# Zero-padded small products and a rearranged first pair of heads in a hashed-attention and two-expert-stage kernel

### What is the reference?

```python
q_bits = (einsum('bhsd,dk->bhsk', q, proj) > 0)       # 6 bits each; k_bits likewise
mask = q_bucket[:, :, :, None] == k_bucket[:, :, None, :]
scores = np.where(mask, scale * q @ k.T, -1e9)
attn = exp(scores - max); attn = attn / (sum(attn) + 1e-9)
x = attn @ v                                          # 2 x 8 heads, 768 tokens, head size 64
h = max(x @ w1, x @ w2, x @ w3); x = h @ w_out        # 1536 x 512, 768 wide
g = elu(x @ w_in); out = g @ w_out2                   # 2048 wide
```

### Which lines change?

- `ones`, `total`, `empty` and `row_max` have 128 rows or columns in place of 12 or 14, filled so that the result is the same. The transpose of the maxima and the sum of v then use 128 columns of weights, and the product of `total` and `empty` is 128 rows deep.
- The second head's part of the first q and k loads and two of the four projection loads are issued by ScalarE.
- TensorE begins with ten transposes of the identity, whose result nobody reads.
- `proj_lo` is computed by GpSimd; the memsets for the third and fourth head's operands come behind it.
- `set_totals` stands at the start of VectorE's program.
- For the first pair, the copies of the high parts wait for `hi_done` and not for `lo_done`; L247's copies come ahead of the bits' copies; and VectorE writes the first head's bits straight into its operand (`first_bits`), so only the second head's bits are copied.
- The first head's maxima go to six PSUM banks in turn.
- The second pair's k transposes, `high` and `low` move from slot -1 to slot 0.

```diff
-        ones = sb("ones", [P, ROWS])
+        ones = sb("ones", [P, P])
...
-        total = sb("total", [ROWS + 2, 2, 2 * D], FP32R)
-        empty = sb("empty", [ROWS + 2, 2, S], FP32R)
+        total = sb("total", [P, 2, 2 * D], FP32R)
+        empty = sb("empty", [P, 2, S], FP32R)
...
-        row_max = sb("row_max", [P, 2, 2, T])
+        row_max = sb("row_max", [P, 2, P])
...
+        first_mx = [banks[:, (RING + i) % 6, :] for i in range(6)]
...
-        mt_ps = mx_ps[0][0:ROWS, HALF:HALF + P]
-        sum_ps = mx_ps[1][0:ROWS, HALF:HALF + D]
+        mt_all = mx_ps[0][:, HALF:HALF + P]
+        mt_ps = mt_all[0:ROWS, :]
+        sum_all = mx_ps[1][:, HALF:HALF + D]
+        sum_ps = sum_all[0:ROWS, :]
...
-            load_qk(0, 0, 0)
+            load_qk(0, 0, 0, heads=(0,))
             sp.wait_ge(consts, 1)
-            for quad in range(4):
+            for quad in range(2):
...
-                    sp.wait_ge(lo_done, split)
+                    if s.off == FIRST_SLOT + 1:
+                        sp.wait_ge(hi_done, 2)
+                    else:
+                        sp.wait_ge(lo_done, split)
                     heads = [(s.off + 2 + a) % GROUP for a in range(2)]
                     for a, slot in enumerate(heads):
                         sp.dma_start(operands[slot][0:D, 0:2, :].bitcast(FP32),
                                      parts[a * D:(a + 1) * D, 1:3, :].bitcast(FP32)).then_inc(spread1[a], 16)
                     if s.off == FIRST_SLOT + 1:
-                        sp.wait_ge(consts, 11)
-                    else:
-                        operands_2(heads)
+                        sp.wait_ge(lo_done, split)
+                    operands_2(heads)
+                    if s.off == FIRST_SLOT + 1:
+                        sp.wait_ge(consts, 7)
+                    if s.off == FIRST_SLOT + 3:
+                        sp.wait_ge(consts, 14)
                     both = s.count(1, 4) if s.g is None else sp.to_reg(s.count(1, 4))
                     sp.wait_ge(bits_done, both)
-                    for quad in range(4):
+                    for quad in range(2 if s.off == FIRST_SLOT + 1 else 0, 4):
...
-                    if s.off == FIRST_SLOT + 1:
-                        operands_2(heads)
...
-            for head in operands:
+            for head in operands[:2]:
...
+            pool.wait_ge(consts, 7)
             pool.memset(neg_block[:], 0.0).then_inc(consts, 1)
-            pool.wait_ge(consts, 12)
+            pool.wait_ge(proj_split, 1)
+            pool.tensor_tensor(proj_lo[:], proj_raw[:], proj_hi[:].bitcast(FP32), ALU.subtract
+                               ).then_inc(proj_split, 1)
+            pool.wait_ge(consts, 8)
...
+            for head in operands[2:]:
...
+            for dst, src, loaded in ((q_raw, q_v, q_in[0]), (k_raw, k_v, k_in[0])):
+                act.dma_start(dst[:, 0, :, 1, :], src[1:2, :, :, :].rearrange("h p t d -> p (h t) d")
+                              ).then_inc(loaded, 16)
+            act.wait_ge(consts, 1)
+            for quad in range(2, 4):
+                dst = proj_raw[quad // 2 * D:(quad // 2 + 1) * D, quad % 2, QUAD * quad:QUAD * quad + 2 * BITS]
+                act.dma_start(dst.rearrange("p (a n) -> p a n", a=2),
+                              proj.unsqueeze(1).to_broadcast([D, 2, BITS])).then_inc(proj_in, 16)
...
+                    if s.off == FIRST_SLOT + 3 and step == 2:
+                        high(Slot(FIRST_SLOT + 2), "k", 2)
...
+            def first_bits(x):
+
+                dve.wait_ge(rows_set, 15)
+                dve.wait_ge(consts, 5)
+                for half in range(2):
+                    rows, cols = slice(QUAD * half, QUAD * half + 2 * BITS), slice(half * HALF, (half + 1) * HALF)
+                    if x == "q":
+                        dve.tensor_scalar(operands[0][D:D + 2 * BITS, Q1, cols], misc[rows, 0, 0:HALF], 0.0,
+                                          half_bits[rows, :], ALU.is_gt, ALU.subtract).then_inc(spread1[0], 8)
+                    else:
+                        dve.tensor_scalar(operands[0][D:D + 2 * BITS, K1, cols], misc[rows, 1, 0:HALF],
+                                          k_above[rows, :], k_times[rows, :], ALU.is_gt, ALU.mult
+                                          ).then_inc(spread1[0], 8)
+                if x == "q":
+                    dve.tensor_scalar(bits[D:P, 0, :], misc[D:P, 0, 0:HALF], 0.0, half_bits[D:P, :], ALU.is_gt,
+                                      ALU.subtract).then_inc(bits_done, 1)
+                else:
+                    dve.tensor_scalar(bits[D:P, 1, :], misc[D:P, 1, 0:HALF], k_above[D:P, :], k_times[D:P, :],
+                                      ALU.is_gt, ALU.mult).then_inc(bits_done, 1)
...
-                if s.off == FIRST_SLOT + 2:
-                    set_totals()
...
+                    if s.off == FIRST_SLOT + 3 and n == 3:
+                        low(Slot(FIRST_SLOT + 2), "k", 2)
...
+                        bank = first_mx[n % len(first_mx)] if m == 0 else mx_ps[n % 2]
+                        dve.tensor_reduce(half_max[:, m % 2, n // 2, n % 2:n % 2 + 1], bank[:, 0:HALF],
...
-                if s.off == FIRST_SLOT:
-                    dve.wait_ge(proj_split, 1)
-                    dve.tensor_tensor(proj_lo[:], proj_raw[:], proj_hi[:].bitcast(FP32), ALU.subtract
-                                      ).then_inc(proj_split, 1)
-                if s.has_tp:
+                if s.off == FIRST_SLOT + 2:
+                    low(s, "q", 1)
+                elif s.has_tp:
...
+            set_totals()
...
+            def spare(times):
+
+                for _ in range(times):
+                    pe.transpose(pv_ps[:, 0:P], ident[:], ident[:])
+
             pe.wait_ge(consts, 3)
+            spare(10)
...
-                    if m == 0:
-                        pe.wait_ge(consts, 11)
                     wait(pe, mrow_done, s.count(1, 1))
 
-                wait(pe, mx_read, s.count(STEPS, STEPS + n - 1))
+                bank = first_mx[n % len(first_mx)] if m == 0 else mx_ps[n % 2]
+                wait(pe, mx_read, n + 1 - len(first_mx) if m == 0 else s.count(STEPS, STEPS + n - 1))
                 t, half = n // 2, (n % 2) * HALF
-                pe.matmul(mx_ps[n % 2][:, 0:HALF], operands[m % GROUP][0:96, Q1, t * P:(t + 1) * P],
+                pe.matmul(bank[:, 0:HALF], operands[m % GROUP][0:96, Q1, t * P:(t + 1) * P],
...
+                        if s.off == FIRST_SLOT + 3 and x == "k" and step == 1:
+                            transposes(Slot(FIRST_SLOT + 2), x, 2)
...
-                        pe.transpose(mt_ps, row_max[:, (s.off + 1) % 2, :, :].rearrange("p a t -> p (a t)"),
-                                     ident[:]).then_inc(mt_ready, 1)
+                        pe.transpose(mt_all, row_max[:, (s.off + 1) % 2, :], ident[:]).then_inc(mt_ready, 1)
...
-                        pe.matmul(sum_ps, ones[:], val_sum[:], start=True, stop=True).then_inc(sum_ready, 1)
+                        pe.matmul(sum_all, ones[:], val_sum[:], start=True, stop=True).then_inc(sum_ready, 1)
```

More of the change, by code:

```diff
@@ L232, in _, with load_qk @@
         def _(sp):
-            def load_qk(pair, par, index):
+            def load_qk(pair, par, index, heads=(0, 1)):
                 pair = held(sp, pair)
@@ L237, in load_qk @@
                 for dst, src, loaded in ((q_raw, q_v, q_in[par]), (k_raw, k_v, k_in[par])):
-                    for a in range(2):
+                    for a in heads:
                         sp.dma_start(dst[:, par, :, a, :], src[bass.ds(pair * 2 + a, 1), :, :, :].rearrange(
@@ L392, in emit @@
                         act.activation(proj_hi[:], proj_raw[:], ACT.Copy).then_inc(proj_split, 1)
-                    if s.has_tp and step == TP_AT[1] + 1:
+                    if s.has_tp and step == TP_AT[1] + 1 and s.off != FIRST_SLOT + 2:
                         high(s, "k", 2)
@@ L446, in take_bits @@
                 if s.off == FIRST_SLOT + 1:
-                    dve.wait_ge(rows_set, 15)
-                if x == "q":
+                    first_bits(x)
+                elif x == "q":
                     last = dve.tensor_scalar(bits[:, 0, :], misc[:, 0, 0:HALF], 0.0, half_bits[:], ALU.is_gt,
@@ L453, in take_bits @@
                                              ALU.mult)
-                last.then_inc(bits_done, 1)
+                if s.off != FIRST_SLOT + 1:
+                    last.then_inc(bits_done, 1)
+            def first_bits(x):
[16 more added lines that the diff above has]
+                                      ALU.is_gt, ALU.mult).then_inc(bits_done, 1)
             def emit(s):
                 m = s.off + 1
-                if s.off == FIRST_SLOT + 2:
-                    set_totals()
                 for n in range(STEPS):
+                    if s.off == FIRST_SLOT + 3 and n == 3:
+                        low(Slot(FIRST_SLOT + 2), "k", 2)
                     if n == MAX_BEFORE[V_AT + 2] and s.has_st:
@@ L467, in emit @@
```

(13 more changed lines are left out.)

18 lines of the change are left out of this document (11 added, 7 removed).

### What did one profiled run look like?

How to read it: one execution, slowest core, us unless ns; L and a number is a source line. 1 busy time by engine, 2 the same in 40 slices (tenths; PEclk the granted TensorE clock), 3 DMA queues, 4 the chain that set the end, 5 groups by cost and what they waited for, 6 DMA issues and landing times.

```text
span 766.3 us, 10420 instructions
## 1 busy us (share of the span) xinstructions
PE 735.5 (96%) x3440; PEld 612.4 (80%) x3440; DVE 386.2 (50%) x610; ACT 408.4 (53%) x802; POOL 385.8 (50%) x348
## 2 busy tenths in 40 slices
PE   4699999989999998999999999999999999999998
PEld 3488888868888886788888888878888888888886
DVE  3677888877888983322222221133334434343433
ACT  1278879777887887112212112155555555565553
POOL 5177889877988997211101001044444454545451
PEclk9599999999999999999999999999999999999999
DMA  6757353562625300202000000123233423253331
GB/s 137 175 119 151 82 131 84 122 139 57 140 64 127 109 0 1 83 0 80 4 21 21 21 21 15 56 82 103 90 107 112 140 82 110 84 164 87 107 97 55
DMA packets 79634, 64.74 MB, mean 84 GB/s; under 512 B 29152, under 2 KB 68832, under 8 KB 79584
## 3 DMA queue, kind: packets, MB, share of 16 engines
q1 hardware_dynamic: 79584, 64.12, 33.0%
HBM read 40.91 MB, written 3.15 MB: 57 GB/s over the span
## 4 chain that ended last, share of the span: by engine, by line
PE 58%; DVE 0%; ACT 0%; issue 0%
PE banks L691 14%; PE banks L693 14%; PE banks L692 14%; PE banks L1034 6%; PE banks L1038 6%; PE banks L1035 6%; DVE g_sb L977 0%; DVE g_sb L973 0%; DVE out_sb L947 0%; ACT gh L932 0%; ACT neg L927 0%
## 5 line engine op out<-in xcount | busy, mean ns | idle before, releaser
L844 POOL TENSOR_TENSOR wl<-raw,wh 128x512 fp32r<-128x512 f32 (+2 forms) x104 | 143.5, 1400 | 300.7 <-ACT wh L860 300.7
L330 POOL TENSOR_TENSOR p_lo<-probs,p_hi 128x384 fp32r<-128x384 f32 x192 | 199.4, 1058 | 64.7 <-ACT p_hi L378 63.9
L691 PE MATMUL banks<-xh,wh 128*128 128x512 f32 x408 | 159.0, 390 | 0.5 <-PEq L125 0.5
L693 PE MATMUL banks<-xh,wl 128*128 128x512 f32 x408 | 158.7, 389 | 0.0
L692 PE MATMUL banks<-xl,wh 128*128 128x512 f32 x408 | 158.7, 389 | 0.0
L377 ACT ACTIVATE probs<-banks 128x384 f32<-128x384 f32 x192 | 94.9, 494 | 46.1 <-PE banks L605 44.6
L477 DVE TENSOR_REDUCE half_max<-banks 128x1 f32<-128x384 f32 x192 | 99.3, 546 | 33.7 <-PE banks L592 32.6
L378 ACT ACTIVATE p_hi<-banks 128x384 fp32r<-128x384 f32 x192 | 94.3, 491 | 0.0
L973 DVE TENSOR_SCALAR g_sb<-banks 128x512 f32<-128x512 f32 x48 | 33.2, 691 | 120.2 <-ACT neg L927 120.2
L691 PEld LDWEIGHTS banks<-xh,wh 128*128 128x128 f32 x408 | 76.6, 188 | 17.1 <-issue 1.1
L692 PEld LDWEIGHTS banks<-xl,wh 128*128 128x128 f32 x408 | 76.6, 188 | 15.9
(11 more groups left out here) (106 smaller groups left out, 1163.0 us busy)
## 6 DMA issues: line engine op xcount, KB each, us to landing
operands<-wh SPq DMA_DIRECT2D x36, 384.0 KB, 7.0
raw<-in_moe_w_in SPq DMA_DIRECT2D x48, 256.0 KB, 2.7
raw<-in_moe_w_out SPq DMA_DIRECT2D x48, 256.0 KB, 2.7
wl<-wh SPq DMA_DIRECT2D x12, 384.0 KB, 6.5
raw<-in_moe_w SPq DMA_DIRECT2D x18, 256.0 KB, 3.9
q_raw<-in_q SPq DMA_DIRECT2D x16, 192.0 KB, 3.5
k_raw<-in_k SPq DMA_DIRECT2D x16, 192.0 KB, 3.8
v_raw<-in_v SPq DMA_DIRECT2D x16, 192.0 KB, 2.4
```

The lines of the kernel that those rows point to most:

```text
L330: pool.tensor_tensor(p_lo[:, at, :], probs[:, step % RING, :], p_hi[:, at, :].bitcast(FP32), ALU.subtract).then_inc(pl_done, 1)
L691: pe.matmul(out, sh, mh, start=first, stop=False)
L693: last = pe.matmul(out, sl, mh, start=False, stop=final)
L844: pool.tensor_tensor(wl[:, j, at:at + cols], raw[:, j, at:at + cols], wh[:, j, at:at + cols].bitcast(FP32), ALU.subtract).then_inc(w_ready, 1)
```

### How fast was the old version?

| | us |
|---|---|
| median of 3 runs | 768.45 (768.22 to 770.23) |
| the profiled execution | 768.09 |
| its span | 766.3 |

### Did it help?

Faster: a run takes 1.5% less time than it did.

| | median us (range) | profiled run | its span |
|---|---|---|---|
| before | 768.97 (768.22 to 770.23) | 768.09 | 766.3 |
| changed | 758.03 (757.17 to 758.18) | 757.17 | 755.4 |

The ratio of the two is 0.9854, 95% interval [0.9837, 0.9871]: faster by 10.9 us. The forecast was 750.0, that is 18.1 us between profiled executions. The time lies in the whole range given, 742.5 to 759, but outside the 745 to 754 of the forecast's own case, and 7.2 us of the gain did not come.

The account below looks back on a forecast made before the run. TensorE was taken to set the pace in attention, DVE and POOL close behind, with a chain of waits ahead of the first score product. 768.09 less 9.6 (padding) and 8.5 (start) gave 750; range 742.5 to 759.

Parts of the forecast that it names:

- the forecast's own case: Whole kernel: 750 us, within 745 to 754; chance 0.57.
- DVE and POOL take half the padding: Rival, attention: POOL queues and exponentials, then scores, wait; padding gives 4.8 us, total 755; chance 0.17.
- Padding at L628: Closing product, 14 rows to 128: 0.38 us excess goes at each of 32, gain 12.2 us, bounds 0 and 12.2.
- Padding at L650 and L656: Maxima transpose and sum of v, 12 columns to 128: 0.15 us times 16, gain 2.4 us, bounds -3.2 and +3.2.
- What is not kept: VectorE's chain to the next slot's third maximum: 5.0 us of the padding's gain waited out, leaving 9.6.
- The rivals of full and of half padding: Full: nothing waited out, start at its early bound, 742.5, chance 0.13. Half: padding 4.8 us, 755, chance 0.17.
- Loads: First q and k loads: both q parts issued at 0.76, q's transposes from 5.28 to 4.6, bounds 4.3 and 5.3.
- Projection starts: Start: `proj_lo` on GpSimd 0.6 us earlier; with the loads TensorE's projection starts at 8.2, before 9.50.
- From the maxima to the first score product: Start: 9.4 us for 15.84 before, so first score product at 22.7 against 33.24, bounds 21.5 and 25.
- Slot 0 and what follows it: Slot 0: 2.0 us longer, bounds 0.5 and 4; gain at slot 1 8.5 us, bounds 4.5 and 11.2.
- The copies' landing ahead of the first tile's reuse: Start: 2.3 MB of copies, 10.4 us from about 10.5, land at 21 to 22, just ahead of need.
- Clock stays down: Rival: waits in slot 0 keep TensorE at 1.2 GHz, 10.4 us per slot; 771 to 781; chance 0.04.

Follow-up runs that it names:

- one_queue: The changed kernel with all first loads and all projection loads on SP, so ScalarE issues no DMA; 756.60 us.
- flat_k_back: The changed kernel with the loop written out, and the second pair's k transposes, `high` and `low` back in slot -1; 751.84 us.
- no_spare: The changed kernel without the ten transposes of the identity; 758.06 us.
- flat_vlo: The changed kernel with the loop written out, and `v_lo` ahead of `low` for k in VectorE's slot 0; 751.52 us.
- start_only: The changed kernel with its small products back at 14 rows and 12 columns, all of the start kept; 767.59 us, before 768.48.
- flat_after: The changed kernel with the hardware loop's two rounds written out; 751.55 us.
- flat_two_banks: The changed kernel with the loop written out, and two banks in place of six for the first head's maxima; 750.59 us.

### Why was the prediction right, and where it was wrong?

The way and the padding were forecast rightly. The size was not: the start was put at 8.5 us and is worth 0.9. The 758.03 lies in the range only because this was stretched up to 759 for other cases, the nearest of them *DVE and POOL take half the padding* (755), which did not happen; the start's own bounds, 4.5 to 11.2, miss. In that the hit is luck. Two of the prediction's sums are also slightly off: the least gain of the start by its own bounds is 33.24 - 25 - 4 = 4.2 and not 4.5, and the early end of the range 742.3 and not 742.5.

**Padding at L628**: right. The successor stands 0.17 to 0.18 us behind, of PEld's 9.7 us of idle time ahead of this line 1.3 are left, and depth alone gave 6.7 us.

**Padding at L650 and L656**: right in sign and size: 0.19 us a group where 0.15 was taken. Alone it gave 3.4 us; 16 x 0.19 is 3.0.

**What is not kept**: right. 12.2 + 3.0 less the measured 9.6 is 5.6 not kept; 5.0 was taken. In the waits of the changed kernel, third maxima and sums are what TensorE's loads stand for:

```profile
PEld banks L645 <- DVE half_max L526: 11.1, 17, 2.2
PEld banks L672 <- ACT inv L370: 9.0, 11, 2.9
```

The rivals of full and of half padding (14.6 and 4.8 us) both miss the 9.6.

**Loads**: wrong in size. "I take 5.28 to 4.6": q's transposes came at 5.05. And k's, whose load is issued earlier too, came later, 7.38 for 6.82. The plain comparison is one_queue, which differs from the changed kernel in the queues alone: q's transposes at 5.62, k's at 7.18, the maxima at 15.61. So the second queue brought q 0.6 us forward, near the 0.7 taken, and k 0.2 back. But even with all loads on one queue q and k come 0.3 and 0.4 later than in the kernel before. Why is not shown; among kernels with the old start q varies from 5.02 to 5.44.

**Projection starts**: wrong, 9.39 for 8.2. GpSimd's `proj_lo` itself is as taken, 0.72 us, but it stands behind `proj_hi`, and this behind a late load. In ScalarE's and GpSimd's timelines of the changed kernel:

```profile
8.02 0.42 ACT L417 ACTIVATE proj_hi<-proj_raw 128x256 fp32r<-128x256 f32 x1 [0.59 <-DMA proj_raw<-in_proj]
```

```profile
8.52 0.72 POOL L322 TENSOR_TENSOR proj_lo<-proj_raw,proj_hi 128x256 fp32r<-128x256 f32 x1 [3.16 <-ACT proj_hi L417]
```

So the start of the maxima came at 15.12 and not at 13.3: 1.2 us of it from here, and most of the rest because all six matmuls for q were still 0.32 us apart: the clock rose only at 12.06, after eight of the twelve. In the profiled execution of flat_k_back they stood some 0.175 us apart from 9.70 on, and its maxima started at 14.20, 0.9 earlier: the 0.9 of that term was sized rightly. But the ten transposes do not bring this about by themselves, since the changed kernel has them too; without them the maxima also came at 15.12 (no_spare).

**From the maxima to the first score product**: right, 9.30 for 9.4, with two misses of 0.5 us that cancel: the reductions ended 7.4 us behind the start for 8.0, and the way from there to the score product took 1.9 for 1.4. VectorE's timeline has the ten reductions back to back:

```profile
17.81 4.74 DVE L526 TENSOR_REDUCE half_max<-banks 128x1 f32<-128x384 f32 x10 [0.96 <-PE banks L645]
```

**Slot 0 and what follows it**: the step that failed. "I take 2.0 us longer", and of the copies for the next pair: "their rows don't show room either way". Slot 0 took 4.7 us longer (21.26 for 16.57 from score product to closing product): k's chain with 1.70 us of wait at 33.04, and matmuls 0.32 us apart until 39.17, that is 14.8 us at 1.2 GHz where it had been some 6. Yet a better size would not have saved the sum: flat_vlo's slot 0 takes 17.74 us (24.50 to 42.24) and gained nothing, since the copies came next. The rows to see it were there: in the kernel before, SP issues them at 34.11 and the maxima that read them start at 50.63, 16.5 us later, with the DMA engines at a share of 0.90 for half of it, in the busy times of the kernel before:

```profile
39.00:47.00 8.00, 7.75 (x42) 6.61 (x40) 5.23 (x10) 4.62 (x12) 5.21 (x6) 0.96 0.90 195
```

With an issue that moves by 3 us, slot 1's work moves by 3 to 5, wherever slot 0's end lies. "Slot 1 at about 41.6" came at 45.9, and in flat_vlo, where it came at 42.4, its maxima stood until 47.31. A term of 3.3 to 5.2 in place of 8.5 would have given 753 to 755.

**The copies' landing ahead of the first tile's reuse**: too early, "21 to 22" against 23.8.

**Not in the prediction at all**: the loop's turn. The change put four DMA issues on ScalarE, priced at 0.7 us each with cover to spare, which they had; their cost came 150 us later, 2.2 us between start_only and the kernel before over the same stretch (16.72 for 14.51). Of the 5.2 us that start_only is ahead at slot 1, this takes 2.2, and the tail of attention 0.9 (TensorE's last wait for `inv` is 2.06 us at 296.47, 1.17 before): 2.0 are left in the profiled execution, 0.9 by the medians.

**Clock stays down**: did not come; from 42 us on the granted clock is 1.00, up to the loop's turn. In a small form it did: slot 0 ran at 1.2 GHz for 8 us more.

Sum: 9.6 of padding as forecast, and 0.9 of start where 8.5 were forecast, make 10.5; measured 10.9.

### What carries over to other kernels?

Pad small products between large ones to the full array where the zeros are free: 32 products of 14 rows and 16 groups of 12 columns cost 9.6 us of 768, and the profile showed them as PEld idle on "issue". Before a start is made earlier, follow the longest chain of transfers and tile reuse through it as well as that of the engines, down to the second use of each tile: the wait that the profile before does not show, because the engines were late enough, is the one that decides. Where a hardware loop jumps back only once, as here, try it written out (4.2 and 6.5 us); and compare the gain at several points of the span, since what is won at one place can be lost at a far one.

### What did the runs show of the hardware?

ScalarE stands at the jump back of the loop: 2.0 to 2.1 us in the kernel before, the three with padding alone and one_queue, 6.0, 5.9 and 6.1 in the changed kernel, start_only and no_spare, in which ScalarE had issued four DMAs some 155 us earlier. In the changed kernel TensorE was idle for 6.25 us behind it and then ran its first 3 us at 1.2 GHz. With the loop written out the stand is gone. The whole stretch over the turn takes 12.9 to 14.9 us with the short stand, 16.0 to 16.7 with the long one and 9.3 without a loop.

A second queue for half of the first loads landed q 0.6 us sooner and k 0.2 us later (5.05 and 7.38 with it, 5.62 and 7.18 in one_queue), and the maxima started 0.5 us sooner (15.12 for 15.61). In time none of it can be told.

A weight load of 12 columns took 91 ns and one of 128 columns 190 ns, and yet the products with 128 columns cost less of TensorE's time, as they were hidden.

The clock came back at different times in kernels with the same start. In slot 0 the matmuls stood 0.175 us apart from 33.17 on in start_only, from 36.90 in flat_after and from 39.17 in the changed kernel, whose programs agree up to there but for the small products; in flat_vlo, with one wait shorter, from 32.04. In flat_vlo and flat_two_banks the granted clock is recorded as 1.00 over 24 to 36 us, although matmuls between 24.5 and 31 stand 0.32 us apart; where the two differ, this text goes by the spacing.
